# Delta-rule attention with two MLPs: X of tile 1 loaded in halves, and a VectorE plan filled up to each evacuation

**Profile.** The page is one execution under the profiler, slowest core; times in us unless marked ns, Lnnn a source line. Parts: engine busy times, 40 slices in busy tenths (PEclk is TensorE's granted clock), DMA queues, the critical chain, the costliest instruction groups (busy, mean ns, idle before and its releaser), DMA issues.

```text
span 898.0 us, 23071 instructions
## 1 busy us (share of the span) xinstructions
PE 850.4 (95%) x10240; PEld 726.4 (81%) x10240; DVE 425.3 (47%) x602; ACT 328.4 (37%) x572; POOL 186.3 (21%) x159
## 2 busy tenths in 40 slices
PE   4349899999999999999999999999999999999998
PEld 4339899888888888878888887888888888888887
DVE  6987757844675587358741102223232322323332
ACT  3334454454335434543444446542121212212111
POOL 1166533132213231323132223410000000000000
PEclk7568999999999999999999999999999999999999
DMA  9532425502451245124503055020020202010011
GB/s 298 183 90 64 125 82 153 177 2 86 129 162 52 82 128 167 36 82 134 172 24 95 11 186 196 0 96 11 1 71 0 71 1 72 1 36 0 7 30 36
DMA packets 51667, 75.16 MB, mean 84 GB/s; under 512 B 5616, under 2 KB 33136, under 8 KB 51184
## 3 DMA queue, kind: packets, MB, share of 16 engines
q1 hardware_dynamic: 49856, 72.80, 27.1%
q10 hardware_dynamic: 1712, 0.89, 0.4%
HBM read 54.79 MB, written 18.87 MB: 82 GB/s over the span
## 4 chain that ended last, share of the span: by engine, by line
PE 88%; DVE 6%; DMA 3%; POOL 1%; issue 1%; ACT 1%; SPq 0%; ACTq 0%; POOLq 0%; DVEq 0%
PE att L1055 48%; PE acc L1055 40%; DMA x_lo<-x_lo_scratch 1%; POOL act_lo L559 1%; DMA w_raw<-in_w 1%; DVE tt L927 1%; DVE tb L910 1%; DVE rw L906 1%; DMA qb<-in_k_t 0%; DVE tx L918 0%; DVE gb L831 0%; DMA ka<-in_k_t 0%; DVE gb L796 0%; DMA x_lo_scratch<-y_lo 0%; DVE rw L895 0%
## 5 line engine op out<-in xcount | busy, mean ns | idle before, releaser
L559 POOL TENSOR_TENSOR act_lo<-act,act_hi 128x512 fp32r<-128x512 f32 (+1 forms) x112 | 134.7, 1204 | 370.5 <-ACT act_hi L579 356.9
L579 ACT ACTIVATE act_hi<-act 128x512 fp32r<-128x512 f32 (+1 forms) x142 | 82.8, 583 | 209.7 <-DVE act L1041 118.4
L1041 DVE TENSOR_TENSOR act<-att,act 128x512 f32<-128x512 f32 x72 | 49.8, 692 | 177.9 <-PE att L1055 177.9
L1055 PE MATMUL acc<-act_hi,w_out_hi 128*128 128x512 f32 (+1 forms) x336 | 126.0, 375 | 1.0 <-POOL act_lo L559 0.5
L1055 PE MATMUL acc<-act_lo,w_out_hi 128*128 128x512 f32 (+1 forms) x336 | 121.3, 361 | 0.0
L1055 PE MATMUL acc<-act_hi,w_out_lo 128*128 128x512 f32 (+1 forms) x336 | 121.3, 361 | 0.0
L1055 PEld LDWEIGHTS acc<-act_hi,w_out_hi 128*128 128x128 f32 x336 | 63.8, 190 | 14.1 <-POOL act_lo L559 3.5
L1055 PE MATMUL att<-x_hi,w_in_hi 128*128 128x512 f32 (+1 forms) x168 | 63.3, 377 | 9.6 <-DMA x_lo<-x_lo_scratch 9.6
L1055 PEld LDWEIGHTS acc<-act_hi,w_out_lo 128*128 128x128 f32 x336 | 63.9, 190 | 9.7
L1055 PEld LDWEIGHTS acc<-act_lo,w_out_hi 128*128 128x128 f32 x336 | 63.9, 190 | 8.4
L668 ACT ACTIVATE act<-act 128x512 f32<-128x512 f32 (+1 forms) x112 | 63.9, 571 | 3.6
(11 more groups left out here) (124 smaller groups left out, 1511.6 us busy)
## 6 DMA issues: line engine op xcount, KB each, us to landing
kb<-in_k_t SPq DMA_DIRECT2D x26, 192.0 KB, 3.4
qb<-in_q_t SPq DMA_DIRECT2D x24, 192.0 KB, 3.5
bv<-in_v_tok SPq DMA_DIRECT2D x12, 384.0 KB, 3.0
kn<-in_k_tok SPq DMA_DIRECT2D x12, 384.0 KB, 3.9
x_hi_scratch<-y_hi SPq DMA_DIRECT2D x48, 96.0 KB, 2.2
x_scratch<-x_out SPq DMA_DIRECT2D x6, 768.0 KB, 3.7
out<-x_out SPq DMA_DIRECT2D x47, 96.0 KB, 2.2
x_lo_scratch<-y_lo SPq DMA_DIRECT2D x44, 96.0 KB, 2.2
```

Of the source, the lines that this page charges most:

```text
L559: nc.gpsimd.tensor_tensor(slot(act_lo, i), slot(act, i), slot(act_hi, i).bitcast(F32), ALU.subtract).then_inc(gl_set, 1)
L579: return nc.scalar.activation(dst, src, ACT.Copy, scale=scale)
L1041: nc.vector.tensor_tensor(a, hid2[(3 * i + j) % 4][:, :], a, ALU.max).then_inc(max_set, 1)
L1055: return nc.tensor.matmul(dst, lhsT, rhs, start=start, stop=stop)
```

**Timings so far.**

| what | value |
|---|---|
| median of 3 runs | 899.33 us (898.94 to 899.6) |
| profiled execution, its own time | 899.78 us |
| its span | 898.0 us |
| TensorE matmuls busy | 850.4 us (95%) |
| VectorE busy | 425.3 us (47%) |
| ScalarE busy | 328.4 us (37%) |
| chain that ended last | PE 88%, DVE 6%, DMA 3% |
| TensorE's waits from 70 to 300 us | DVE tx L918 2.3 us, one; DMA x_lo 1.9 us, two |

**Task.**

```python
def _attn_ref(q, k, v, beta):                  # (4, 8, 768, 48): batch, heads, tokens, head dim
    k_n = k / (np.linalg.norm(k, axis=-1, keepdims=True) + 1e-06)
    state = zeros((B, H, D, D))
    for t in range(S):
        y[:, :, t] = einsum('bhd,bhde->bhe', q_t, state)
        v_old = einsum('bhde,bhd->bhe', state, k_t)
        state = state + b_t * einsum('bhd,bhe->bhde', k_t, v_t - v_old)
    return y

x = attention output as (3072 tokens, 384)
h = np.maximum(x @ w_in, 0.0)                  # w_in (384, 2048)
x = (h * h) @ w_out                            # w_out (2048, 384)
h = np.maximum(np.maximum(x @ w1, x @ w2), x @ w3)   # each (384, 768)
out = h @ w_out2                               # (768, 384)
```

**Patch.**

`x_load` takes a range of columns. For tile 1 it is called twice: the first 256 columns after query scores of chunk 3, when the first half of tile 0 has left `x_hi` and `x_lo` and the result of chunk 2 is stored, and the other 256 at the old place. The other tiles are loaded whole. In `vector_order`, `fill` may put in an operation whose input is free only later than `ve`, if it still ends in time, and in tile 0 it fills to 0.2 us before an evacuation instead of 1.0 (0.0 in the opening as before).

```diff
--- before.py
+++ after.py
@@ -308,13 +308,13 @@
         def vector_order():
             us = {"K": 1.3, "X": 2.3, "T": 2.3, "Q": 1.4, "R": 1.3, "V": 1.3, "S": 1.8, "Y": 2.1, "H": 2.05, "P": 2.05}
             on_ve = {"norm": 2.2, "X": 1.2, "T": 1.2, "Q": 1.4, "R": 1.1, "S": 1.1, "Y": 1.4, "weights2": 2.3, "split": 1.8}
-            out, todo, pe, ve, opening = [], [], 4.0, 4.0, True
+            out, todo, pe, ve, opening, tile = [], [], 4.0, 4.0, True, 0
             free = {}
 
             def fill(until):
                 nonlocal ve
-                while todo and free.get(todo[0][:3], 0) <= ve and ve + todo[0][3] <= until:
-                    ve += todo[0][3]
+                while todo and max(ve, free.get(todo[0][:3], 0)) + todo[0][3] <= until:
+                    ve = max(ve, free.get(todo[0][:3], 0)) + todo[0][3]
                     out.append(todo.pop(0)[:3])
 
             def flush(r, last):
@@ -337,6 +337,7 @@
                         pe = max(pe, ve)
                     scale = 0.55 if what in "HP" and i < N0 else 2 if opening and what in "TVYSQ" else 1
                     pe += 2.5 if w == ("X", 0) else us[what] * scale
+                tile += what == "result"
                 if w == ("x", 0):
                     pe, opening = max(pe, 70.5), False
                 if what == "root":
@@ -348,7 +349,7 @@
                     free["gather", i // 2, 0] = pe + 1.6
                 if what in on_ve:
                     if what in us:
-                        fill(pe - (0.0 if opening else 1.0))
+                        fill(pe - (0.0 if opening else 0.2 if tile == 0 else 1.0))
                     ve = max(ve, pe) + on_ve[what]
                     if w not in (("R", 0), ("Q", 0), ("T", 0)):
                         out.append((what, i, 0))
@@ -437,13 +438,14 @@
                         sp.wait_ge(st_y0_lo[g], N_ST // 4 * (j + 1))
                         sp.dma_start(x_lo[:, :, cols].bitcast(F32), xl_v[:, :, cols]).then_inc(ld_x0[j], 16)
 
-            def x_load(t):
-                sp.wait_ge(st_y, N_ST * 2 * t)
-                sp.wait_ge(h_p, step0(t))
-                cols = slice(t * TT_, t * TT_ + TT_)
+            def x_load(t, to):
+
+                sp.wait_ge(st_y, N_ST * (2 * t - (to.stop < TT_)))
+                sp.wait_ge(h_p, NF if to.stop < TT_ else step0(t))
+                cols = slice(t * TT_ + to.start, t * TT_ + to.stop)
                 for k in range(KM):
-                    sp.dma_start(x_hi[:, k, :].bitcast(F32), xh_v[:, k, cols]).then_inc(ld_x[k], 16)
-                    sp.dma_start(x_lo[:, k, :].bitcast(F32), xl_v[:, k, cols]).then_inc(ld_x[k], 16)
+                    sp.dma_start(x_hi[:, k, to].bitcast(F32), xh_v[:, k, cols]).then_inc(ld_x[k], 16)
+                    sp.dma_start(x_lo[:, k, to].bitcast(F32), xl_v[:, k, cols]).then_inc(ld_x[k], 16)
 
             def x2_store(t):
                 sp.wait_ge(xo_set, t * KM + KM)
@@ -489,6 +491,8 @@
                     kb_load(1)
                 elif what == "Q" and 0 < i and i + 1 < NS:
                     q2_load(i + 1)
+                    if i == 3:
+                        x_load(1, slice(0, HALF_T))
                 elif what == "R" and i + 1 < NS:
                     kb_load(i + 1)
                 elif what == "V" and i + 1 < NS:
@@ -507,7 +511,7 @@
                         qb_load(2)
                         qb_load(3)
                 elif what == "x" and i:
-                    x_load(i)
+                    x_load(i, slice(HALF_T if i == 1 else 0, TT_))
                 elif what == "weights2" and i == 0:
                     sp.wait_ge(st_y, N_ST * (NS - 2))
                     sp.wait_ge(s_set, 2 * NS)
@@ -1228,7 +1232,7 @@
                 cols, tok = slice(P * f, P * f + P), cols_of(i)
                 for k in range(KM):
                     if f == 0 and t:
-                        pe.wait_ge(ld_x[k], 32 * t)
+                        pe.wait_ge(ld_x[k], 32 * t + 32)
                     last = split_product(in_bank(hid[i % 2], i), w_in_hi[:, k, cols], w_in_lo[:, k, cols],
                                          x_hi[:, k, tok], x_lo[:, k, tok], k == 0, k == KM - 1)
                 last.then_inc(h_p, 1)
```

**Estimate beforehand.** TensorE was taken to bound the kernel from 70 to 300 us. Two stops, 4.05 + 3.9 = 8 us at most, less 2 us, gave 6 us gained: 893.3 us, range 890.5 to 897.0.

**After the run.** Faster: a run takes 0.57% less time than it did.

The changed kernel takes 894.65 us (median of 10 runs, 891.73 to 897.75) against 899.39 us of the kernel before (10 runs, 897.83 to 901.51). The ratio is 0.9943 with a 95% interval of 0.9927 to 0.9959, so about 5.1 us are gained (0.0057 x 899.39), between 3.7 and 6.6.

A forecast was written before the change was run, and what follows sets the result against it.

The forecast's parts named there:

- the wait for X: Load of X for tile 1: TensorE waits 1.56 us for a middle part and about 0.6 us for the last, 2.2 us.
- The first stop: At 101.9 us TensorE waits 2.35 us for VectorE's chunk 1 transpose, then loses 1.7 us to clock 0.66; 4.05 us to gain.
- How much VectorE could move: Before four evacuations ahead of the chunk 1 transpose, filling to 0.2 us instead of 1.0 moves about 3.2 us forward, less leftovers.
- The clock behind that wait: After the wait for X of tile 1, clock 0.50 for 2 us and 0.64 for 2 us: 1.7 us to gain.
- The 2 us taken off for late evacuations: Deducted from 8 us: inverse operations right up to an evacuation make some evacuations late, and a rest of one stop may stay.
- the second stop: TensorE's stop at the load of X for tile 1: 2.2 us waiting plus 1.7 us clock, nearly all 3.9 us to go.
- The way to a slower time: Every tile: VectorE stands before a gather, delaying evacuations; two 2.35 us stops eat the gain, three give 903 us; slower 0.07.

**Why the prediction was right, and where its sum was off.**

The prediction was 893.3 us, in a range from 890.5 to 897.0, faster with a chance of 0.84. Measured were 894.65 us, with a gain of 5.1 us where 6 were forecast. Two stops of TensorE, one in the first tile of the first MLP and one at the start of the second, are gone, and they are the main cause: 2.35 and 1.9 us of waiting were recorded there before, with a halved clock behind each, and none after. Most of the gain is from the first: with VectorE's new plan alone, and X loaded whole, the kernel took in two measurements 0.9963 and 0.9962 of the time before (intervals 0.9946 to 0.9979 and 0.9949 to 0.9974), 3.3 to 3.4 us. The halves alone gave 0.9989 (0.9974 to 1.0004), about 1 us. The whole change has 0.9943, so the halves are worth some 1.7 us once the plan is in (0.9962 - 0.9943 = 0.0019); the intervals of these two ratios overlap, so this share is an estimate, which the traces support: the wait for X is there in both profiles of the plan alone (1.5 and 1.2 us) and in none with the halves loaded early.

**The first stop, forecast at 2.35 us of waiting and 1.7 us of clock: right in its mechanism.** VectorE ended the transpose of the inverse too late, and TensorE waited 2.35, 2.33 and 2.3 us for it in the three profiles with the old plan. It waited for nothing in the five with the new one. All three with the old plan have a halved clock behind the stop (1.7, 1.7 and 3.4 us lost), and none of the five has. From the first block of the first MLP to the first product of the inverse, the old plan took 37.22, 37.59 and 36.79 us, the new one 34.45 to 35.04 us in five profiles: 2.4 us less, before the clock's share. The medians of the plan alone show 3.3 to 3.4 us instead of 4.05, which the intervals of both (up to 4.9 and 4.6 us) allow. The Trainium skill, "TensorE: Matmul & The Clock Gate", section "What's actually happening", says that the clock follows how busy TensorE has been recently, between 1.2 and 2.4 GHz. By that rule the fall comes after the stop and goes with it, and behind this stop the traces agree: 0.66 over 5 us in the kernel before, and 1.00 where the stop is gone.

**How much VectorE could move, forecast as 4 x 0.8 = 3.2 us less a remainder: right in outcome, from two errors that cancel.** The idle time before the four evacuations fell by 4.6 us, as the wider limit also let whole operations of about 1 us into gaps that had just been too short. But three multiplications, now beside GpSimd's operations, took 1.66 us longer, and nothing in the forecast had allowed for that. That it came out is in part luck. The transpose ended 2.72 us sooner, 2.5 us when counted from the first block of the MLP (which began 0.24 us sooner). That is just the stop: 0.10 us of it is left.

**The wait for X, forecast as 2.2 us, gone nearly whole: right that it goes, too large in size.** In the three profiles with half of X loaded early no wait for it was recorded, and with both halves asked for at the old place it was 0.5 us. The last transfers took 2.3 us to land instead of 5.1 and carried 128 KB instead of 256. From the first issue of this group to the last landing it was 171.77 + 5.48 - 169.49 = 7.8 us, and it is about 167.58 + 2.3 - 165.30 = 4.6 us: 3.2 us sooner, where 2.5 were estimated. The wait itself is smaller than forecast and varies: 1.9, 1.2, 1.5 and 1.2 us as recorded in the four profiles with X whole. The 2.2 us held a misreading: the wait for the last part was taken as about 0.6 us, and the profile before records 0.34 (start, us, instruction, idle before):

```profile
177.30 0.50 PE L1055 MATMUL att<-x_hi,w_in_hi 128*128 128x512 f32 x1 [0.34 <-DMA x_lo<-x_lo_scratch]
```

**The clock behind that wait, forecast as 1.7 us: this step failed.** It was read from one profile and counted as a fixed price. In the three other profiles with X whole (the kernel before once more, and the new plan alone twice) TensorE waited 1.2 to 1.5 us there and the nine matmuls behind it took 2.05 us at full clock, where the first profile had 3.55 us at 0.50. The term was worth 1.7 us in one execution of four, about 0.4 us on average. The one fall came behind the longest of the four waits (1.9 us), so whether it comes by chance or goes by the length of the wait is not shown. With 0.4 in its place the sum is 2.35 + 1.7 + 2.2 + 0.4 = 6.7 us, and with waits of 1.5 us (the mean of the four) instead of 2.2 it is 6.0 us; with the mean of the three profiles, 2.3 us, for the clock behind the first stop it is 6.5 us. In the traces the way from the first block of the MLP to the third block of tile 1 took 114.9 and 112.9 us before, and 106.9 and 108.9 us after, 6.0 us less in the mean; the 108.9 us hold a gap of 1.34 us inside a product that belongs to neither stop. The interval of the measured gain, 3.7 to 6.6 us, holds 6.0 and just holds 6.5.

**The 2 us taken off for late evacuations: the number helped by luck, and its reason did not hold.** From 70 to 300 us in the profile after TensorE waited once, for 0.3 us, and that for GpSimd, so no evacuation was late enough to matter. The 2 us made up for the second stop being priced too high: 1.3 us too much for its clock and 0.7 for its wait.

**The way to a slower time, a VectorE that stands before operations whose input is not there yet: it did not come.** In the lists that the two programs make, the new freedom to wait for an input moves one single operation, a gather ahead of one evacuation in tile 1. The other moves come from the limit of 0.2 us, and all but one of those lie in tile 0. By these lists the gain of the plan comes from the limit, 0.2 us instead of 1.0; no run took the two apart.

**What to carry to other kernels.**

Price a stop of the bottleneck engine in two terms: the wait, which repeated within 0.02 us at one stop and within 0.7 us at the other, and the clock behind it, which may not come at all. For the second, take another profile of the unchanged kernel before counting on it. When an engine's idle gaps are filled, look at what its neighbour runs in those gaps, because the moved operations may take longer there (here 1.66 of 4.6 us). And split a transfer by what each part has to wait for: half of X could go ahead of the last store's landing, and with both halves at the old place in the queue that alone left a wait of 0.5 us where the whole load had 1.2 to 1.5.

**What the runs showed of the hardware.**

- Behind stops of a similar size the granted clock behaved differently. After 2.3 us of waiting it was halved in three profiles of three, for 3.4 us of time twice and for nearly 7 us once. After 1.2 to 1.9 us, in two parts, it was halved in one of four, behind the 1.9. It stayed at 1.00 behind a gap of 1.34 us and behind a wait of 0.5 us, each in one profile. The stops also differ in what follows (a product of 128 matmuls of 32x32 behind the first, matmuls of 128x512 behind the second), so length alone is not shown to decide.
- A multiplication of 128x768 elements on VectorE took 0.96 us while GpSimd was idle (three profiles of three) and 1.78 us when it began 0.05 us behind an operation of GpSimd's (five of five). The scheduler's model in the kernel has one duration for both.
- From the third block of tile 1 to the end, where nothing of note differs, eight profiles took from 716.1 to 719.6 us, in no relation to the change. So 2 us can't be read from a pair of profiles. The two first profiles, 7.8 us apart where the medians are 4.7, differ by only 0.4 us there (716.1 and 716.6 us); their 8.0 us lie between the first block of the MLP and the third block of tile 1 (114.9 and 106.9 us), and 1.7 of them are the clock behind the second stop, which came in one profile of four.
- One product on TensorE had a gap of 1.34 us in its middle that no other engine explains. Its cause stays open.
